# VectorE transposes q and k of the last six units, GpSimd combines the first pair of x

### Which function is being tuned?

```python
q_c, k_c, v_c = (z.reshape(4, 8, 9, 64, 64) for z in (q, k, v))   # 576 tokens, 9 chunks
scores = q_c @ k_c.transpose(0, 1, 2, 4, 3) / 8
attn = softmax(scores)
x = (attn @ v_c) -> (2304 tokens, 512)
x = ((x @ w_a) * (x @ w_b)) @ w_out            # 512 -> 1536 -> 512
h = x @ w_in                                    # 512 -> 2048
g = (a0 + a1*h + a2*h^2 + a3*h^3) / (1 + |b0|*|h| + |b1|*h^2 + 1e-6)
out = g @ w_out2                                # 2048 -> 512
```

### What was edited?

For units 12 to 17, q and k no longer pass through TensorE and ScalarE. Each is loaded in eight DMAs of 32 token rows, arranged so that every 32x32 block lies where VectorE's transpose of 32x32 blocks leaves the operand of the scores matmul in place; VectorE writes it straight to the SBUF tile that ScalarE wrote before. The two halves of the operand have chunk and head parity exchanged, which the scores matmuls follow by their index. A slot with such a unit is free once VectorE has read it. The eight operations on the first pair of x go from VectorE to GpSimd, each in two halves, before the sums of the weights. Two loads of weights are issued later (after units 12 and 13 in place of 10 and 12).

```diff
...
     SCALE = 1.0 / math.sqrt(HD)
     QC = 1.0 + 1e-6
     SHIFT = 60
+    Q32 = 32
+    BLOCKED = (12, 13, 14, 15, 16, 17)
 
 
     def by_token(x, chunk, n):
...
 
     def landed(slot, unit):
         return 16 * sum(loads(n) for n in range(slot, unit + 1, RING))
+
+    def qk_loads(unit):
+        return 8 if unit in BLOCKED else loads(unit)
+
+    def qk_landed(unit):
+        return 16 * sum(qk_loads(n) for n in range(unit % RING, unit + 1, RING))
+
+    def whole(unit):
+        return sum(n not in BLOCKED for n in range(unit + 1))
+
+    def whole_before(unit):
+        return max(n for n in range(unit) if n not in BLOCKED)
 
     with ExitStack() as ctx:
         def sb(name, shape, dt=F32):
...
                     sp.dma_start(dst[i * rows:(i + 1) * rows, :].rearrange("p (h d) -> p h d", h=H),
                                  by_token(x, 2 * unit + i, 2 // n)).then_inc(loaded, 16)
 
+            def load_blocked(x, dst, unit, loaded):
+                for tb in range(2):
+                    for c, dh in ((0, 0), (1, 0), (0, 1), (1, 1)):
+                        batch, chunk = divmod(2 * unit + c, NCH)
+                        at, tok = (2 * c + dh) * Q32, chunk * CH + tb * Q32
+                        to = dst[at:at + Q32, :].rearrange("p (h b d) -> p h b d", h=H, b=2)[:, :, tb, :]
+                        sp.dma_start(to, x[batch, :, tok:tok + Q32, dh * Q32:(dh + 1) * Q32].rearrange("h t d -> t h d")
+                                     ).then_inc(loaded, 16)
+
             def load_qk(unit):
                 slot = unit % RING
-                if unit >= RING:
-                    sp.wait_ge(qT_done, unit - RING + 1)
-                load(q, qk_raw(slot)[0], unit, q_loaded[slot])
-                if unit >= RING:
-                    sp.wait_ge(kT_done, unit - RING + 1)
-                load(k, qk_raw(slot)[1], unit, k_loaded[slot])
+                ld = load_blocked if unit in BLOCKED else load
+                if unit - RING in BLOCKED:
+                    sp.wait_ge(qT_copied, unit - RING + 1)
+                elif unit >= RING:
+                    sp.wait_ge(qT_done, whole(unit - RING))
+                ld(q, qk_raw(slot)[0], unit, q_loaded[slot])
+                if unit - RING in BLOCKED:
+                    sp.wait_ge(kT_copied, unit - RING + 1)
+                elif unit >= RING:
+                    sp.wait_ge(kT_done, whole(unit - RING))
+                ld(k, qk_raw(slot)[1], unit, k_loaded[slot])
 
             def load_v(unit):
                 if unit >= RING:
...
             for unit in range(2 * RING + 1, UNITS):
                 load_v(unit - RING)
                 load_qk(unit)
-                if unit == 10:
+                if unit == 12:
                     load_ab(0)
-                if unit == 12:
+                if unit == 13:
                     load_ab(1)
             sp.dma_start(coef[:, 0:4], a.partition_broadcast(P)).then_inc(coef_loaded, 16)
             sp.dma_start(coef[:, 4:6], b.partition_broadcast(P)).then_inc(coef_loaded, 16)
...
                                                    ALU.subtract)
                 last.then_inc(w2_ready, 1)
 
+            def combine(out, in0, in1, op):
+                for k in range(2):
+                    last = nc.gpsimd.tensor_tensor(out[:, k, :], in0[:, k, :], in1[:, k, :], op)
+                last.then_inc(t_made, 1)
+
+            def make_first_t():
+                raw, (t1, t2, t4) = x_raw(0), t_raw(0)
+                pool.wait_ge(ab_done, 2 * G1)
+                pool.wait_ge(x_hi_done, 2 * UPT)
+                pool.wait_ge(x_ready, 2 * UPT)
+                combine(raw, x_block(x_hi, 0, 0, 1), x_block(x_lo, 0, 0, 1), ALU.add)
+                pool.wait_ge(t_made, 1)
+                combine(t1, raw, x_block(x_hi, 0, 0, 0), ALU.subtract)
+                pool.wait_ge(t_made, 2)
+                combine(t1, t1, x_block(x_lo, 0, 0, 0), ALU.subtract)
+                combine(t4, x_block(x_hi, 0, 1, 1), x_block(x_lo, 0, 1, 1), ALU.add)
+                pool.wait_ge(t_made, 4)
+                combine(t2, t4, t1, ALU.subtract)
+                combine(raw, t4, raw, ALU.subtract)
+                pool.wait_ge(t_made, 6)
+                combine(t4, x_block(x_hi, 0, 1, 0), t2, ALU.subtract)
+                pool.wait_ge(t_made, 7)
+                combine(t4, t4, x_block(x_lo, 0, 1, 0), ALU.add)
+
             for i in range(FIRSTS):
                 rest_first(i)
+            make_first_t()
             sums(0)
             sums(1)
             rest_ws(0)
...
                 return last
 
             def transpose_q(u):
-                pe.wait_ge(q_loaded[u % RING], landed(u % RING, u))
+                pe.wait_ge(q_loaded[u % RING], qk_landed(u))
                 if u > 0:
-                    pe.wait_ge(qT_copied, u)
+                    pe.wait_ge(qT_copied, whole_before(u) + 1)
                 if u > 2 * RING:
                     pe.wait_ge(x_ready, u - RING + 1)
                 transposes(QT, qk_raw(u % RING)[0]).then_inc(qT_done, 1)
 
             def transpose_k(u):
-                pe.wait_ge(k_loaded[u % RING], landed(u % RING, u))
+                pe.wait_ge(k_loaded[u % RING], qk_landed(u))
                 if u > 0:
-                    pe.wait_ge(kT_copied, u)
+                    pe.wait_ge(kT_copied, whole_before(u) + 1)
                 if u > 2 * RING:
                     pe.wait_ge(x_ready, u - RING + 1)
                 transposes(KT, qk_raw(u % RING)[1]).then_inc(kT_done, 1)
...
                     pe.wait_ge(x_ready, RING + 1)
                 for r in range(HP):
                     for cc in range(2):
-                        at = slice((2 * r + cc) * CH, (2 * r + cc + 1) * CH)
                         for h in range(2):
-                            rows, half = slice(h * HD, (h + 1) * HD), h ^ cc
+                            row, col = (cc, h) if u in BLOCKED else (h, cc)
+                            rows, half = slice(row * HD, (row + 1) * HD), h ^ cc
+                            at = slice((2 * r + col) * CH, (2 * r + col + 1) * CH)
                             to = slice(D // 2 + r * CH, D // 2 + (r + 1) * CH)
                             last = nc.tensor.matmul(ps[half * CH:(half + 1) * CH, SC + cc, to],
                                                     qT[rows, at], kT[rows, at], start=True, stop=True)
...
                 if u == RING:
                     pe.wait_ge(sub_done, RING + 2)
                 elif u > RING:
-                    pe.wait_ge(qT_copied, min(u + RING, UNITS))
-                    pe.wait_ge(kT_copied, min(u + RING, UNITS))
+                    pe.wait_ge(qT_copied, whole_before(min(u + RING, UNITS)) + 1)
+                    pe.wait_ge(kT_copied, whole_before(min(u + RING, UNITS)) + 1)
                 vs = v_raw(u % RING)
                 for r in range(HP):
                     for cc in range(2):
...
                 scores(p + 4)
                 transpose_attn(p + 3)
                 merged_half(t, r, 0)
-                transpose_qk(p + 5)
+                if p + 5 not in BLOCKED:
+                    transpose_qk(p + 5)
                 merged_half(t, r, 1)
             times_v(UNITS - 3)
             scores(UNITS - 1)
...
                 nc.scalar.copy(first_w(HI, at, to - at), y_flat[:, at:to]).then_inc(w_hi_done, 1)
 
             def copy_q(u):
-                act.wait_ge(qT_done, u + 1)
+                act.wait_ge(qT_done, whole(u))
                 if u > 0:
                     act.wait_ge(scores_done, u)
                 nc.scalar.copy(qT, ps[:, QT, :]).then_inc(qT_copied, 1)
 
             def copy_k(u):
-                act.wait_ge(kT_done, u + 1)
+                act.wait_ge(kT_done, whole(u))
                 if u > 0:
                     act.wait_ge(scores_done, u)
                 nc.scalar.copy(kT, ps[:, KT, :]).then_inc(kT_copied, 1)
...
 
             def copy_part(t, c):
                 act.wait_ge(part_done, DC * t + c + 1)
+                if t == TILES // 2:
+                    act.wait_ge(qT_copied, UNITS - RING + c // 2 + 1)
+                elif t > TILES // 2:
+                    act.wait_ge(qT_copied, UNITS)
+                    act.wait_ge(kT_copied, UNITS)
                 nc.scalar.copy(y_flat[:, t * 4 * TILE + c * TILE:t * 4 * TILE + (c + 1) * TILE],
                                ps[:, PART_BANKS[c], 0:TILE]).then_inc(part_copied, 1)
 
...
                     copy_part(t, 0)
                     copy_part(t, 1)
                 exp(p + 4)
-                if p + 5 < UNITS:
+                if p + 5 < UNITS and p + 5 not in BLOCKED:
                     copy_qk(p + 5)
                 if r < G1:
                     copy_b(G1 * t + r)
...
             shift(4)
             total(4)
 
-            def make_first_t(step):
-                raw, (t1, t2, t4) = x_raw(0), t_raw(0)
-                if step == 0:
-                    dve.wait_ge(ab_done, 2 * G1)
```

(30 more changed lines are left out.)

### What did one profiled run look like?

How to read it: one execution, slowest core, us unless ns; L and a number is a source line. 1 busy time by engine, 2 the same in 40 slices (tenths; PEclk the granted TensorE clock), 3 DMA queues, 4 the chain that set the end, 5 groups by cost and what they waited for, 6 DMA issues and landing times.

```text
span 879.6 us, 14893 instructions
## 1 busy us (share of the span) xinstructions
PE 873.0 (99%) x5848; PEld 828.6 (94%) x5848; DVE 670.3 (76%) x887; ACT 504.5 (57%) x769; POOL 403.4 (46%) x482
## 2 busy tenths in 40 slices
PE   8999999999999999999999999999999999999998
PEld 7999999999999999999999999999998998998996
DVE  5777765667766677666565989988899899898887
ACT  5656654444444454444435787866666666665662
POOL 0330245999998899889974155300321022300000
PEclk9999999999999999999999999999999999999999
DMA  9985212222222222231211300011000200000002
GB/s 201 208 193 111 60 50 61 72 72 66 59 69 71 63 71 72 70 109 58 65 49 49 108 1 1 1 41 56 1 1 1 96 1 1 1 0 37 37 37 108
DMA packets 104261, 53.39 MB, mean 61 GB/s; under 512 B 58880, under 2 KB 95744, under 8 KB 104192
## 3 DMA queue, kind: packets, MB, share of 16 engines
q1 hardware_dynamic: 104192, 52.45, 22.4%
HBM read 47.71 MB, written 4.72 MB: 60 GB/s over the span
## 4 chain that ended last, share of the span: by engine, by line
PE 97%; SPq 1%; DMA 1%; DVE 0%; issue 0%; ACT 0%; DVEq 0%
PE ps L625 40%; PE ps L676 25%; PE ps L852 22%; PE ps L543 2%; PE ps L606 1%; PE ps L613 1%; PE ps L618 1%; PE ps L614 1%; PE ps L772 1%; PE ps L776 1%; PE ps L773 1%; SPq L323 1%; PE ps L580 1%; DMA y<-in_k 1%; PE ps L665 0%; DVE y L1510 0%
## 5 line engine op out<-in xcount | busy, mean ns | idle before, releaser
L625 PE MATMUL ps<-x_hi,w 128*128 128x384 f32 x864 | 230.4, 336 | 0.0
L852 PE MATMUL ps<-w,g_hi 128*128 128x512 f32 x576 | 177.5, 391 | 0.0
L487 POOL TENSOR_TENSOR w<-w 128x256 fp32r<-128x256 f32 x64 | 69.2, 1105 | 209.3 <-ACT w L1005 209.3
L625 PEld LDWEIGHTS ps<-x_hi,w 128*128 128x128 f32 x864 | 157.0, 188 | 1.8
L625 PE MATMUL ps<-x_lo,w 128*128 128x384 f32 x432 | 144.7, 335 | 0.0
L676 PE MATMUL ps<-x_hi,w 128*128 128x384 f32 x480 | 133.8, 334 | 0.0
L852 PEld LDWEIGHTS ps<-w,g_hi 128*128 128x128 f32 x576 | 107.4, 188 | 21.0 <-ACT g_hi L1244 0.4
L625 PE MATMUL ps<-g_hi,w 128*128 128x384 f32 x480 | 126.5, 334 | 0.0
L852 PE MATMUL ps<-w,g_lo 128*128 128x512 f32 x288 | 112.1, 392 | 0.0
L472 POOL TENSOR_TENSOR w<-w 128x256 fp32r<-128x256 f32 x112 | 86.0, 807 | 50.9 <-ACT w L992 49.8
L1397 DVE TENSOR_TENSOR y<-y,ps 128x384 f32<-128x384 f32 x120 | 65.2, 552 | 52.8 <-PE ps L625 52.5
(11 more groups left out here) (125 smaller groups left out, 1633.8 us busy)
## 6 DMA issues: line engine op xcount, KB each, us to landing
w<-in_moe_w_out SPq DMA_DIRECT2D x31, 256.0 KB, 3.1
out<-y SPq DMA_DIRECT2D x18, 256.0 KB, 2.0
y<-in_q SPq DMA_DIRECT2D x16, 256.0 KB, 4.6
y<-in_k SPq DMA_DIRECT2D x16, 256.0 KB, 4.6
y<-in_v SPq DMA_DIRECT2D x16, 256.0 KB, 4.8
w<-in_moe_w_a SPq DMA_DIRECT2D x16, 256.0 KB, 3.1
w<-in_moe_w_b SPq DMA_DIRECT2D x16, 256.0 KB, 3.5
w<-in_moe_w_in SPq DMA_DIRECT2D x16, 256.0 KB, 3.9
```

What stands on the lines that cost most here:

```text
L487: last = nc.gpsimd.tensor_tensor(lo[:, at:at + HALF], raw[:, at:at + HALF], hi[:, at:at + HALF], ALU.subtract)
L625: last = nc.tensor.matmul(dst, left, right, start=n == 0, stop=n == 3 * len(pairs) - 1)
L852: last = nc.tensor.matmul(out_bank(n), left[:, 2 * (m % 2) + e, u * P:(u + 1) * P], w[:, slot2(fp), right, DC * HALF + e * D:DC * HALF + ( ...
```

### What were the times without the change?

| what | value |
|---|---|
| time, median of 3 runs | 882.12 us (881.91 to 882.38) |
| time of the profiled execution | 881.54 us |
| its span on the core | 879.6 us |
| PE (TensorE) busy | 873.0 us, 99% of the span |
| DVE (VectorE) busy | 670.3 us, 76% |
| ACT (ScalarE) busy | 504.5 us, 57% |
| POOL (GpSimd) busy | 403.4 us, 46% |
| share of PE in the chain that ended last | 97% |
| of it, PE line 543 (the transposes) | 2% |
| DMA packets in all; under 512 B | 104261; 58880 |

### Faster or slower?

New time over old: 1.011, so slower.

The changed kernel takes 892.11 us (median of 4 runs, 891.74 to 893.15) against 882.25 us for the kernel before in the same comparison: a ratio of 1.011 (95% interval 1.0098 to 1.0122), 9.9 us slower. The span of the profiled execution grew by 10.3 us, from 879.6 to 889.9.

The account below looks back on a forecast made before the run. TensorE paces attention, but in-order issuing binds: from 52.81 us, 53 for issues, 4 other loads, 4 landing, 1.3 transposes make the last unit ready near 115 us against 109.6, ending about 6 us later: 888 us, 877 to 900.

Parts of the forecast that it names:

- the step from the last load to the end of the kernel: End of attention stage: TensorE works in order, would wait for the last unit, and the kernel ends about 6 us later.
- VectorE too full: Rival set up after the traces, attention stage: VectorE has too much to do; split loads alone would take 882 us; no chance given.
- GpSimd in the way: Rival set up after the traces: GpSimd has too much to do or disturbs VectorE; split loads alone 882 us; no chance given.
- packets of 128 bytes: Rival set up after the traces: small packets slow the DMA engines; split loads alone 882 to 884 us; no chance given.
- TensorE's gain: Attention stage, six periods: transposes of q and k leave TensorE, 0.97 us each, at most 5.8 us, perhaps 3 to 4.
- VectorE's two transposes: VectorE, per changed unit: two transposes of 512 columns, 0.6 to 0.7 us each, replace one 1.48 us operation.
- GpSimd's new work: GpSimd in the attention stage: the added work falls where it mostly waits and should cost nothing.
- The cost of an issue: DMA queue: 0.55 us per small load, between 0.37 alone and 0.66 in a row; 96 loads take 53 us.
- The other side: DMA queue: at 0.43 us per issue, last unit ready near 104 us, loads stay ahead, 878 us; chance of faster 0.3.
- When the last unit is ready: End of the loads and VectorE's transposes: last unit ready at about 115 us, its scores before at about 109.6 us.
- the other loads and the gaps beside them: DMA queue: loads of v and of weights between the small loads, 4 us.
- the landing: DMA queue, after the last issue: 4 us for the last load to land, before 1.3 us of VectorE transposes.

### Why was the prediction right, and where it was too small?

The prediction was 888 us (877 to 900), slower, because 96 small loads issued by one engine in order would come too late. Measured were 892.11 us against 882.25. The direction and the mechanism were right; the loss was 9.9 us where 5.75 were forecast, and the step from the last load to the end of the kernel was too small.

**Main cause: the number of loads that SyncE issues.** q and k of six units come in 96 loads in place of 14, and with those of v and of weights between them the queue is busy from 53.24 to 113.29 us, while the DMA engines are busy for 0.51 of that time. With the loads of q and k of those units split into eight in the kernel before, and nothing else changed but the place of the two loads of weights, the kernel took 890.23 us, 8.2 us slower than before. With the whole change but the old loads it took 878.73 us, 3.3 us faster. With half of the units changed, so 48 small loads, it took 880.72 us. So the issues cost what the change loses, and the rivals (VectorE too full, GpSimd in the way, packets of 128 bytes) fall: the split loads alone had packets of 256 bytes and the engines' old work, and the kernel with three units had packets of 128 bytes without the loss.

**TensorE's gain: the size right, the reason only in part.** It was said that the transposes hold TensorE for 0.97 us per period, 5.8 us in all, and that only 3 to 4 could be had, since VectorE's period hardly shrinks. Without the late loads the gain was 3.3 us. But 0.97 us was read from a row of weight loads, which overlap the matmuls: in the kernel before a period with the transposes takes 6.73 us and one without them 5.85, so 0.88 us each and 5.3 us in all could be had. And with the old loads the gain did not shrink evenly. Of five periods three took 5.85 us, the full gain, and two took 6.89 and 6.58; there TensorE waited 0.41 us for VectorE and twice 0.25 us for ScalarE. VectorE, busy for 9.83 of 10 us, is thus one limit and not the only one, and that 3 to 4 fits so well is in part luck. VectorE's two transposes took 0.66 to 0.71 us each, where 0.6 to 0.7 was the estimate. GpSimd's new work was said to cost nothing, and with the old loads TensorE waits for it nowhere from 60 to 140 us.

**The cost of an issue: right.** 0.55 us per load was taken, between a lone issue of 0.37 us and four in a row at 0.66. The median was 0.45 us with some 0.05 us between two, and the twelve groups of eight took 54.0 us in all, 0.56 us each, as some take 1 to 2 us. The other side, 0.43 us per load with the gap included, did not come.

**When the last unit is ready: right, with luck.** VectorE was through with the last k at 115.55 us (114.84 + 0.71), where 115 was forecast. But the terms of that sum missed both ways. The queue started 0.4 us later than forecast, the 96 issues took 1.0 us more, and the other loads and the gaps beside them took 6.1 us in place of 4. Against that, VectorE could start on the last k 1.55 us after the last issue ended and needed only its one transpose of 0.71 us behind it, where 4 us for the landing and 1.3 us for the transposes had been set down. So 3.5 us too little and 3.0 us too much nearly cancelled.

**What failed is the step from there to the end.** The prediction let TensorE go on as soon as the last unit was transposed, 5.4 us later than before. Two terms were missing:

- *v stands in the same queue.* The prediction counted the loads of v as time on the queue, and not as loads that come late themselves. The product with v of unit 15 comes ahead of the scores of unit 17 on TensorE, and its load was issued at 114.30, behind the 16 issues of unit 17; by estimate it landed near 118. So the scores started at 118.91 and not at 115.55: 3.4 us. With v issued one unit earlier that product ran at 113.13 without a wait. But then the last product with v came only 1.16 us earlier, since k, and the softmax work that VectorE does after its transpose, came just behind, and the time of 890.89 us is not clear of the changed kernel's 892.11. The late v is one face of the late queue, not a second cause.
- *TensorE ran slower after its stall.* From the scores of unit 17 to the last product with v the kernel before takes 10.04 us (109.62 to 119.66) and the changed one 11.01 (118.91 to 129.92): 1.0 us. After TensorE had stood still for 4.78 us, the granted clock was 0.50 from 118 to 120 us, the 1.2 GHz level, and 1.00 again from 122. With the split loads alone, where the last stalls were 1.38 and 0.34 us, the granted clock stayed at 1.00 and the same way took 10.05 us. The Trainium skill, page "TensorE: Matmul & The Clock Gate", section "What's actually happening", describes a gate that passes half of the pulses when the array was idle; the trace agrees with its 0.50.

The sum: 5.9 us to the last transpose (109.62 to 115.55, where 5.4 were forecast), 3.4 us for v, 1.0 us for the clock: 10.3, as much as lies between the two spans. These are distances between marks of the same two timelines, so that they add up proves nothing more; what each is due to rests on the waits and the clock just told.

The split loads alone and the whole change end close together (8.2 and 9.9 us slower), though the one still has the transposes on TensorE. This fits: in both, the queue is busy with q and k until late (111.6 and 113.3 us) and sets the end of the attention stage, so what the engines save before that is waited away. What the two profiled executions differ by at the last product with v, 1.62 us, is 0.66 us at the scores of unit 17 and 0.96 us behind them, where only the whole change ran at the lower clock.

### What carries over to other kernels?

A layout that one engine could make cheaply may ask for many small loads. Count the issues per period of the pipeline before the bytes: 16 loads at 0.56 us are 9 us, and the period was 6.7 us. The loads' lead hid that lag for three units (880.72 us) and could not hide it for six (892.11 us). When a queue falls behind, all that stands in it falls behind, so look at the loads behind the ones that were changed. And a fix of the wait that ends last is worth only the distance to the next one: with v issued earlier, 2.8 us at the scores became 1.2 us at the last product with v.

### What was not expected of the hardware?

The time to issue a load hardly depended on its content here: a load of 32 KB took a median of 0.451 us as 256 runs of 128 bytes and 0.431 us as 128 runs of 256 bytes, and a load of v, 256 KB in 1,024 runs as a rule, took a median of 0.51 us in the same queue (ten loads from 49.7 us on, 0.37 to 1.25 us). The Trainium skill, page "DMA: Bandwidth & Descriptors", section "Issuing engines are not separate DMA queues", says that the sequencer's time to start a DMA "is usually small relative to the DMA itself". For one load that agrees with the trace (0.45 us beside 2.1 us to landing); for a row of them it does not help, as issues add up and landings overlap.
